# Steps 217 to 225 instead of 210 to 219 for the weight sums of the first network

## What was changed

One list of two numbers: the steps in which the two chunks of weight sums begin. Both chunks still take four steps, so the sums and their low parts are made in steps 217 to 220 and 222 to 225, where they were made in 210 to 213 and 216 to 219. The high parts move with them. The step of the load stays 206, and the steps of the token sums (`T1_AT`) and their splits (`SPLIT1_AT`) stay 230 and 232.

```diff
@@ -439,7 +439,7 @@
         S1_FROM, S1_EVERY = [None, 2 - FRONT1, 62, 125], [None, 1, 1, 2]
         S2_FROM, S2_EVERY = [None, 26, 89, 167], [None, 3, 3, 3]
         EARLY = -5
-        A1_LOAD, SUM1_AT, T1_AT, SPLIT1_AT = 206, [210, 216], 230, 232
+        A1_LOAD, SUM1_AT, T1_AT, SPLIT1_AT = 206, [217, 222], 230, 232
         RAW_AT = 207
         M2_FROM = BREAK + 5
         Z_AT = BREAK + 9
```

## The program it belongs to

```python
def _attn_ref(x, filt_r, filt_i):                 # x: 4 x 3008 x 256
    X = np.fft.rfft(x, axis=1)
    Y = X * (filt_r + 1j * filt_i)[None, :, :]
    return np.fft.irfft(Y, n=x.shape[1], axis=1).astype(np.float32)

def _moe_ref(x, w_in, w_out):                     # 12032 tokens, 256 -> 2048 -> 256
    r = np.maximum(x @ w_in, 0.0)
    return (r * r @ w_out).astype(np.float32)

def _moe2_ref(x, w_gate, w_val, w_out):           # 256 -> 1536 -> 256
    g = x @ w_gate
    silu = g * (1.0 / (1.0 + np.exp(-g)))
    return (silu * (x @ w_val) @ w_out).astype(np.float32)
```

## Baseline

| | |
|---|---|
| median of 3 runs | 2295.36 us (2293.54 to 2295.84) |
| the profiled execution's own time | 2294.98 us |
| its span | 2293.2 us |
| TensorE busy | 2273.8 us (99%) |
| TensorE weight loads | 1884.0 us (82%) |
| VectorE busy | 1607.5 us (70%) |
| ScalarE busy | 1266.4 us (55%) |
| GpSimd busy | 76.7 us (3%) |
| granted TensorE clock, mean | 0.999 |

### Profiler output for the unedited kernel

How to read it: one execution, slowest core, us unless ns; L and a number is a source line. 1 busy time by engine, 2 the same in 40 slices (tenths; PEclk the granted TensorE clock), 3 DMA queues, 4 the chain that set the end, 5 groups by cost and what they waited for, 6 DMA issues and landing times.

```text
span 2293.2 us, 30895 instructions
## 1 busy us (share of the span) xinstructions
PE 2273.8 (99%) x10573; PEld 1884.0 (82%) x10573; DVE 1607.5 (70%) x2592; ACT 1266.4 (55%) x2371; POOL 76.7 (3%) x137
## 2 busy tenths in 40 slices
PE   9999999999999999999999999999999999999999
PEld 6788888888888788888888888888888888888887
DVE  5657656765576457777668877777777777777776
ACT  5656655655565446666655555555555555555554
POOL 3100100000000100000000000000000000000000
PEclk9999999999999999999999999999999999999999
DMA  9734443433242310000013101001001011011000
GB/s 292 210 99 131 123 136 111 132 114 97 84 134 86 109 52 10 19 1 19 19 44 132 51 1 37 28 10 37 19 19 37 1 37 37 1 37 35 3 19 19
DMA packets 89452, 148.26 MB, mean 65 GB/s; under 512 B 10172, under 2 KB 39580, under 8 KB 89296
## 3 DMA queue, kind: packets, MB, share of 16 engines
q1 hardware_dynamic: 80864, 131.98, 17.7%
q0 software_dynamic: 8432, 14.31, 2.4%
HBM read 99.58 MB, written 46.66 MB: 64 GB/s over the span
## 4 chain that ended last, share of the span: by engine, by line
PE 94%; DVE 2%; ACT 2%; issue 1%; DMA 1%; POOL 0%; SPq 0%; DVEq 0%; ACTq 0%
PE psum L1796 30%; PE psum L1798 30%; PE psum L1797 30%; PE psum L1926 2%; DVE g_full L1498 1%; PE psum L1817 1%; ACT g_hi L959 0%; ACT prod L1094 0%; PE psum L1805 0%; PE psum L1856 0%; PE psum L1846 0%; DMA a_raw<-m_weights 0%; DVE psum L1485 0%; ACT e_full L959 0%; PE psum L1831 0%
## 5 line engine op out<-in xcount | busy, mean ns | idle before, releaser
L1514 DVE SCALAR_TENSOR_TENSOR prod<-psum,act_out 128x512 f32<-128x512 f32 (+1 forms) x256 | 172.6, 674 | 276.8 <-ACT act_out L1109 275.7
L959 ACT ACTIVATE g_hi<-g_full 128x512 fp32r<-128x512 f32 x392 | 247.2, 631 | 168.4 <-DVE g_full L1498 79.1
L1109 ACT ACTIVATE act_out<-psum 128x512 f32<-128x512 f32 (+1 forms) x256 | 149.6, 584 | 299.4 <-PE psum L1798 297.4
L1796 PE MATMUL psum<-g_hi,m_hi 128*128 128x512 f32 (+1 forms) x768 | 305.4, 398 | 6.8 <-DVE z_raw L1527 5.6
L1343 DVE TENSOR_TENSOR g_lo<-g_full,g_hi 128x512 fp32r<-128x512 f32 x392 | 268.4, 685 | 56.4 <-ACT g_hi L959 52.4
L1798 PE MATMUL psum<-g_hi,m_lo 128*128 128x512 f32 (+1 forms) x768 | 297.1, 387 | 0.0
L1797 PE MATMUL psum<-g_lo,m_hi 128*128 128x512 f32 (+1 forms) x768 | 295.7, 385 | 0.0
L1796 PE MATMUL psum<-g_hi,m_out 128*128 128x512 f32 (+1 forms) x576 | 221.9, 385 | 0.4 <-DVE g_lo L1343 0.4
L1797 PE MATMUL psum<-g_lo,m_out 128*128 128x512 f32 (+1 forms) x576 | 221.6, 385 | 0.0
L1798 PE MATMUL psum<-g_hi,m_out 128*128 128x512 f32 (+1 forms) x576 | 221.5, 385 | 0.0
L1796 PE MATMUL psum<-zq_hi,s_hi 128*128 128x512 f32 x528 | 205.7, 390 | 0.2 <-DVE prod L1548 0.2
(11 more groups left out here) (168 smaller groups left out, 4596.0 us busy)
## 6 DMA issues: line engine op xcount, KB each, us to landing
filt_in<-filt SPq DMA_DIRECT2D x36, 512.0 KB, 4.0
zq_raw<-z_scratch SPq DMA_DIRECT2D x44, 256.0 KB, 3.5
x_in<-x SPq DMA_DIRECT2D x48, 192.0 KB, 3.2
A_scratch<-a_out SPq DMA_DIRECT2D x48, 192.0 KB, 2.2
a_in<-A_scratch SPq DMA_DIRECT2D x36, 256.0 KB, 3.8
B_scratch<-b_out SPq DMA_DIRECT2D x36, 256.0 KB, 2.6
b_in<-B_scratch SPq DMA_DIRECT2D x96, 96.0 KB, 2.7
z_scratch<-z_raw SPq DMA_DIRECT2D x15, 512.0 KB, 4.2
```

Source lines behind the costliest of these rows:

```text
L959: return nc.scalar.activation(dst, src, ACT.Copy)
L1109: nc.scalar.activation(act_out[n % 2][:, 0:w], psum[:, n % 3, 0:w], ACT.Relu).then_inc(relu_done, 1)
L1514: nc.vector.scalar_tensor_tensor(out=prod[n % 2][:, 0:w], in0=psum[:, n % 3, 0:w], scalar=0.0, in1=act_out[n % 2][:, 0:w], op0=ALU.max, op ...
L1796: nc.tensor.matmul(dst, wh, vh, start=start, stop=False, skip_group_check=True)
```

## On the chip

New time over old: 0.9964, so close to no change.

The changed kernel takes 2286.92 us (median of 7 runs, 2286.37 to 2288.37), the kernel before in the same comparison 2295.36 us (median of 7 runs, 2293.45 to 2297.41). The ratio is 0.9964 with a 95% interval of 0.9954 to 0.9974: 8.4 us faster, between 6.0 and 10.6 us.

The account below looks back on a forecast made before the run. TensorE was taken to bound the kernel at full clock (99% busy) except for one hole; 2295.4 - 7.7 (hole) + 0.2 (possible loss to late group loads) = 2287.9 us. Predicted 2287.8 us, range 2286.0 to 2290.6.

Parts of the forecast that it names:

- The hole, forecast at 7.72 us: Step from TensorE's product at 763.83 us: takes 11.37 us where the next takes 3.65, costing 7.72 us of the path.
- Two parts of the cost, idling and clock: TensorE awaiting the accumulator copy: 5.62 us idle, then matmuls at first stretched from 0.40 to 0.80 us.
- a sum so late that the raw weights have landed: First weight sum, seven steps (25.6 us) later: comes near 787 us, weights land at about 768, VectorE no longer waits.
- The 0 to 1 us to be lost again: Group loads of steps 212 and 213, needed sooner while raw weights saturate the queues: may cost 0 to 1 us.
- The 0.2 us in the sum: Amount added in the forecast's sum, 2295.4 - 7.7 + 0.2, beside the possible group-load loss of 0 to 1 us.
- The moved steps too full: Eight moved steps: asked whether too full; old second half with the same work per step ran TensorE without a gap.
- The forecast's worst case: Eight moved steps: VectorE falls behind, TensorE waits 1.5 us in each, 12 us against 7.7, ending at 2299.7; slower: 0.03.

## Looking back

### Why the prediction was right

The main cause: in the kernel before, VectorE waited 6.84 us for a load of raw weights in step 210, and the copy of an output accumulator, which TensorE needed in step 211, stood behind that wait in VectorE's program. TensorE stopped for 5.62 us and then ran about 4 us at half clock, which together cost 7.7 us. Moving the first weight sum behind the copy removes both, and the kernel goes from 2295.36 to 2286.92 us; with the sum moved only that far, by one step, it took 2287.24 us.

**The hole, forecast at 7.72 us: right.** The forecast read the cost off one step, which took 11.37 us where 3.65 was normal; after the change the same stretch takes 3.66 us, so the trace gives back 7.71 us. The span of the profiled execution shrank by 8.2 us. Of the other 0.5 us, 0.42 were already there at the matmul where the hole began (763.41 against 763.83 us): at the start of the kernel TensorE waited 0.3 us for a reload of scratch data, 0.7 in the profile of before, which this change does not touch. The rest is 0.1 us.

**Two parts of the cost, idling and clock: right.** The next matmul was due at 764.60 us and came at 770.39, 5.79 us late (the 5.62 us of idling count from the end of the matmul before). The nine matmuls behind it took 4.00 us (770.39 to 774.39) at a granted clock of 0.50, that is 1.2 GHz, where the changed kernel takes 2.07 us (764.19 to 766.26) at 1.00, 2.4 GHz: 1.93 us more, together 7.72. These are rows that this is read from; the first three and the stretch of 1 us with its clock of 0.50 are of the kernel before, the last is of the changed one:

```profile
770.98 0.63 PE L1797 MATMUL psum<-g_lo,m_hi 128*128 128x512 f32 x1
771.41 0.63 PE L1798 MATMUL psum<-g_hi,m_lo 128*128 128x512 f32 x1
774.39 1.03 PE L1926 MATMUL psum<-w,b_in 96*128 96x94 f32 x8
...
771.00:772.00 1.00, 1.00 (x4) 0.81 (x3) 1.00 (x2) 0.00 (x0) 0.00 (x0) 0.50 0.00 0
...
766.26 1.03 PE L1926 MATMUL psum<-w,b_in 96*128 96x94 f32 x8
```

With 22 otherwise useless matmuls put into the hole the copy stayed late, but the matmuls behind it ran at full clock, and the kernel took 2292.90 us, 2.6 us less than before. The Trainium skill, page "TensorE: Matmul & The Clock Gate", section "Wait — 56ns, not 53.3ns?", states a start-to-start time of 426.7 ns for 512 columns at the lower clock; the trace agrees, with starts at 770.98 and 771.41, 0.43 us apart.

**Order, not only arrival, decides.** The prediction put the gain down to a sum so late that the raw weights have landed and VectorE no longer waits. That is what happened, but it is more than was needed: with the first chunk moved by a single step, to 211, VectorE still waited 3.00 us for the weights, now behind the copy, and the kernel took 2287.24 us. TensorE has blocks of three earlier steps to work on, and this wait, which delayed only squares and splits of the newest block, fitted into that. Moving only the second chunk changed nothing (ratio 0.9997 [0.9988, 1.0006]).

**Arrival sets the size of the hole.** With the sums left in place, a first chunk that waits only for its own half of the weights took 2287.83 us, TensorE being idle for 0.93 us; a load one step later took 2298.40 us, with TensorE idle for 8.80. A sum one step earlier lengthened TensorE's wait to 7.3 us in the trace, but its 1.6 us of time is not clear of noise.

**The 0 to 1 us to be lost again: not seen.** The prediction feared that the group loads, needed sooner without the hole, would come late behind the raw weights. The slowest took 4.4 us in the changed kernel (4.3 before) and no wait of TensorE ended on one. The 0.2 us in the sum was a term too many. What else lies between 2287.8 forecast (the sum itself gives 2287.9) and 2286.9 is within the noise: the gain is known to between 6.0 and 10.6 us. The fear was sound as a mechanism: with both weight loads issued ahead of a group load, that load took 7.8 us in the profiled execution and TensorE waited 2.61 us for it. The median of that variant was 4.5 us better than before, but how much of the lost gain is this wait is open, since its runs fall into two groups (2287.6 to 2290.3 and 2293.0 to 2295.2 us), and the only one profiled, of the second group, was already 3.5 us behind the profile of before when it reached the place.

**The moved steps too full: no.** The forecast's worst case was VectorE falling behind in the moved steps. With all the work squeezed into half as many steps VectorE was 3.8 to 4.0 us busy of each 4 and fell 0.4 us behind, and the kernel still took 2287.25 us with TensorE busy throughout. Beside this, the change's 6.5 of 10 us is far from the limit.

### What to carry to other kernels

An engine that runs its program in order makes everything behind a wait late: before an instruction that may wait for a load, look at what else stands behind it within the length of that wait, and put the instruction behind whatever frees an accumulator for the busiest engine. One step further was worth as much here as seven (2287.24 against 2286.92 us). Give each part of a load its own semaphore if its first user needs only that part (2287.83 us with the sums where they were). The Trainium skill, page "DMA: Bandwidth & Descriptors", section "Rules for kernel authors", advises to issue a transfer early and wait on its semaphore late; the runs here agree for the wait (8.3 us for one step), but the earlier issue was worth only 4.5 us by the medians, and in its profile it pushed back another transfer.

### What the runs showed of the hardware

- Idle time of TensorE cost more than itself: in the 5.62 us of idling the granted clock fell (0.77 on average between 767 and 768 us, 0.50 from there), and it came back only between 774 and 775 us, so that the matmuls from 770.39 to about 774.4 us ran at 1.2 GHz. In the profiled run with both weight loads issued ahead of a group load, 2.61 us idle were followed by a clock of 0.50 as well; there the clock fell only after TensorE had resumed at 769.26 (matmuls of 0.63 us from 770.8 to 772.9). After the 0.93 us gap of the run in which the first sum waited only for its own half of the weights, the clock stayed at 1.00.
- The length of a gap alone did not decide. At the start of the kernel two profiles show TensorE waiting 1.3 us for the same reload: in one (all sums squeezed into half the steps) the clock was 0.50 from 64 to 70 us, in the other (the sum one step earlier) it stayed at 1.00. In a third (both loads issued ahead), with 1.5 us, it was 0.50 too; in the other seven, with at most 0.8 us, it stayed. What else decides, no run here shows. So one kernel's executions can differ by some us for a reason far from the change: with the sums squeezed into half the steps, four at a mean clock of 1.000 took 2285.73 to 2287.44 us, two at 0.999 took 2289.82 (the profiled one) and 2290.57.
- VectorE's instructions overlap a little. Each of 128x512 is listed with 0.68 us, but with the sums squeezed into half the steps they start about 0.6 us apart (790.81, 791.42, 792.02 us), and six took 3.73 us (from 795.90 to 799.63). The 4.1 us a step that had been worked out from the durations was too much.
- Group loads of 96 KB took 2.5 us in the middle and at most 4.3 (before) and 4.4 (after) while 2 MB of weights were under way, but 7.8 us when issued behind all of them.
